# Where VectorE does the gate normalisation of a two-stage mixture kernel, and in which order it makes its first sums

### What does this kernel compute?

```python
def _moe2_ref(x, w_gate, w1, w2):
    N, D = x.shape                      # 2304, 512
    E = w_gate.shape[1]                 # 8
    logits = x @ w_gate
    logits = logits - logits.max()
    P = np.exp(logits)
    for _ in range(8):
        P /= P.sum(1, keepdims=True) + 1e-09
        P /= P.sum(0, keepdims=True) + 1e-09
        P *= N / E
    out = np.zeros((N, D))
    for e in range(E):
        h = np.maximum(x @ w1[e], 0.0)
        ye = h @ w2[e]
        out += P[:, e:e + 1] * ye
    return out
```

### What does the change do?

In the first pair the eight sums on VectorE are made in another order: S1 of both halves first, then S2, S3, S4 of the first half and S2 of the second, then the copy of the gate logits and their maximum (which stood before the addition of A12), then S3 and S4 of the second. The first layer of the next pair is divided: the half that stood with the other ahead of the third product stays there, the other goes behind it. The first row and column sum of the gates moves from before the addition of pair 1's A11 to behind pair 0's S3. Rounds 1 to 4 stand at (pair, product) (1, 1), (1, 4), (2, 1), (2, 4); the last four are done on VectorE at the ends of pairs 3 to 6, after the addition of S3, on column sums that TensorE makes ahead of S1 of the same pair. TensorE's small matmuls keep their number.

```diff
-    GATES_AT, MAX_AT, SHARE_AT, EXP_AT = (0, 1), (0, 2), (0, 4), (1, 0)
-    ROUND_AT = [(1, 4), (2, 1), (2, 4), (3, 2), (4, 0), (5, 0), (6, 0), (7, 0)]
-    UNSCALED = ROUND_AT[-1][0]
+    FIRST_MADE = (2, 6, 8, 7)
+    FIRST_PLAIN_READ, FIRST_HALF_READ = (4, 7), (5, 8)
+    GATES_AT, MAX_AT, SHARE_AT = (0, 2), (0, 2), (0, 4)
+    ROUND_AT = [(1, 1), (1, 4), (2, 1), (2, 4)]
+    END_ROUNDS = (3, 4, 5, 6)
+    SUMS_AT = ROUND_AT + [(p, S1) for p in END_ROUNDS]
+    UNSCALED = END_ROUNDS[-1] + 1
...
# TensorE
-                            pe.wait_ge(s_sum_ready, 8 * n + 4 * s - 4)
+                            pe.wait_ge(s_sum_ready, 8 * n + 4 * s - 4 if n > 1 else FIRST_HALF_READ[s])
...
-                if (p, k) in ROUND_AT:
-                    pe.wait_ge(gate_vec, 5 + ROUND_AT.index((p, k)))
+                if (p, k) in SUMS_AT:
+                    pe.wait_ge(gate_vec, 5 + SUMS_AT.index((p, k)))
...
+                if first and p - 1 in END_ROUNDS and at == 1:
+                    pe.wait_ge(sums_read, END_ROUNDS.index(p - 1) + 1)
+                if first and (p == 1 or p - 1 in END_ROUNDS) and at == 2:
+                    pe.wait_ge(gate_vec, 5 if p == 1 else 6 + SUMS_AT.index((p - 1, S1)))
...
-                        if ahead and at == (2 if first and p == 0 else 0):
+                        if first and p == 0 and at in (2, 3):
+                            hidden(e1, p1, parity1, at - 2, n1, before)
+                        if ahead and at == 0 and not (first and p == 0):
                             for s in range(2):
                                 hidden(e1, p1, parity1, s, n1, before)
...
# ScalarE
-                    act.wait_ge(s_sum_ready, 8 * n + 4 * s - 8 + 3)
+                    act.wait_ge(s_sum_ready, 8 * n + 4 * s - 8 + 3 if n > 1 else FIRST_PLAIN_READ[s])
...
-                act.wait_ge(s_sum_ready, 8 * n + 4 + (1, 2, 4, 3)[i])
+                act.wait_ge(s_sum_ready, 8 * n + 4 + (1, 2, 4, 3)[i] if n else FIRST_MADE[i])
...
# VectorE
+            def first_sums():
...
+                s1(0)
+                s1(1)
+                s2(0)
+                s3(0)
+                s4(0)
+                s2(1)
+                dve.wait_ge(gate_pe, 2)
+                link(dve.tensor_copy(kept, bank[bank_of(*GATES_AT)][:, 2 * P:2 * P + TILES * GATES].rearrange("p (t g) -> p t g", t=TILES)))
+                dve.tensor_reduce(one_stat[:, 0:1], kept, AX.XY, ALU.max).then_inc(gate_vec, 1)
+                s3(1)
+                s4(1)
...
-                if (p, k) == EXP_AT:
-                    dve.wait_ge(gate_act, 1)
-                    rows_then_columns(small)
...
+            def round_at_end(p):
+
+                small = bank[bank_of(p, S3)]
+                if p == 0:
+                    dve.wait_ge(gate_act, 1)
+                    rows_then_columns(small)
+                if p in END_ROUNDS:
+                    inv = small[:, 2 * P + GATES:2 * P + 2 * GATES]
+                    dve.reciprocal(inv, bank[bank_of(p, S1)][:, 2 * P:2 * P + GATES]).then_inc(sums_read, 1)
+                    dve.wait_ge(sums_read, END_ROUNDS.index(p) + 1)
+                    scaled = scale_columns(inv)
+                    if p == END_ROUNDS[-1]:
                         scaled.then_inc(gate_vec, 1)
                         dve.wait_ge(gate_vec, 5 + SINKHORN_ROUNDS)
                     else:
...
-            for s in range(2):
-                sums_first(0, 0, s, 0)
-                sums_second(0, 0, s, 0)
+            first_sums()
...
                         add_product(e, p, at, k, parity, first)
+                        if first and k == S3:
+                            round_at_end(p)
```

More of the change, by code:

```diff
@@ L134, in attention_then_two_moes @@
     assert MADE_ORDER[-1] == T3
+    FIRST_MADE = (2, 6, 8, 7)
+    FIRST_PLAIN_READ, FIRST_HALF_READ = (4, 7), (5, 8)
     PHASE = 112
-    GATES_AT, MAX_AT, SHARE_AT, EXP_AT = (0, 1), (0, 2), (0, 4), (1, 0)
-    ROUND_AT = [(1, 4), (2, 1), (2, 4), (3, 2), (4, 0), (5, 0), (6, 0), (7, 0)]
-    assert all(k in FRESH for _, k in [GATES_AT, MAX_AT, SHARE_AT, EXP_AT] + ROUND_AT)
-    assert len(ROUND_AT) == SINKHORN_ROUNDS
-    UNSCALED = ROUND_AT[-1][0]
-    assert ROUND_AT[-1][1] == 0
+    GATES_AT, MAX_AT, SHARE_AT = (0, 2), (0, 2), (0, 4)
+    ROUND_AT = [(1, 1), (1, 4), (2, 1), (2, 4)]
+    END_ROUNDS = (3, 4, 5, 6)
+    SUMS_AT = ROUND_AT + [(p, S1) for p in END_ROUNDS]
+    assert all(k in FRESH for _, k in [GATES_AT, MAX_AT, SHARE_AT] + SUMS_AT)
+    assert len(SUMS_AT) == SINKHORN_ROUNDS
+    UNSCALED = END_ROUNDS[-1] + 1
     SCALED_IN = {(0, 7): (0, 4), (1, 0): (4, 7), (1, 1): (7, 10), (1, 2): (10, 12), (1, 3): (12, 14)}
@@ L337, in attention_then_two_moes @@
         t3_rest_ready = sem("t3_rest_ready")
+        sums_read = sem("sums_read")
         t_lo_ready = sem("t_lo_ready")
@@ L1008, in gate_logits @@
                 for t in tiles:
-                    pe.matmul(to[:, 2 * P + t * GATES:2 * P + (t + 1) * GATES], c_stack[:, t * P:(t + 1) * P], gate_stack[:, :],
-                              start=True, stop=True)
+                    last = pe.matmul(to[:, 2 * P + t * GATES:2 * P + (t + 1) * GATES], c_stack[:, t * P:(t + 1) * P], gate_stack[:, :],
+                                     start=True, stop=True)
+                if tiles[-1] == TILES - 1:
+                    last.then_inc(gate_pe, 1)
             def fill_between(count):
@@ L1529, in _, with s1, s2, s3 @@
             kept = gates[:, 0:TILES, 0:GATES]
+            def first_sums():
+                halves = [slice(2 * s, 2 * s + 2) for s in range(2)]
+                def s1(s):
+                    dve.wait_ge(a2_copied, s + 1)
+                    dve.scalar_tensor_tensor(out=s_sum[:, 0, halves[s], :], in0=first_half(s)[:, :, 1, :], scalar=0.0,
+                                             in1=a_plain[:, s, 0, :, :], op0=ALU.max, op1=ALU.add).then_inc(s_sum_ready, 1)
+                def s2(s):
+                    dve.wait_ge(a11_copied, s + 1)
+                    dve.wait_ge(s_sum_ready, s + 1)
+                    dve.scalar_tensor_tensor(out=s_sum[:, 1, halves[s], :], in0=first_half(s)[:, :, 0, :], scalar=0.0,
+                                             in1=s_sum[:, 0, halves[s], :], op0=ALU.max, op1=ALU.subtract).then_inc(s_sum_ready, 1)
+                def s3(s):
+                    dve.scalar_tensor_tensor(out=s_sum[:, 3, halves[s], :], in0=first_half(s)[:, :, 1, :], scalar=0.0,
+                                             in1=a_plain[:, s, 1, :, :], op0=ALU.max, op1=ALU.subtract).then_inc(s_sum_ready, 1)
+                def s4(s):
+                    dve.wait_ge(s_sum_ready, 3 * s + 3)
+                    dve.scalar_tensor_tensor(out=s_sum[:, 2, halves[s], :], in0=second_half(s)[:, :, 0, :], scalar=0.0,
+                                             in1=s_sum[:, 1, halves[s], :], op0=ALU.max, op1=ALU.add).then_inc(s_sum_ready, 1)
+                s1(0)
[9 more added lines that the diff above has]
+                s4(1)
             def rows_then_columns(small):
@@ L1543, in gate_step @@
                 small = bank[bank_of(p, k)]
-                if (p, k) == GATES_AT:
-                    link(dve.tensor_copy(kept, small[:, 2 * P:2 * P + TILES * GATES].rearrange("p (t g) -> p t g", t=TILES)))
-                    dve.tensor_reduce(one_stat[:, 0:1], kept, AX.XY, ALU.max).then_inc(gate_vec, 1)
                 if (p, k) == MAX_AT:
@@ L1556, in gate_step, with scale_columns @@
                     link(dve.reciprocal(inv, small[:, 2 * P:2 * P + GATES]))
-                    scaled = dve.scalar_tensor_tensor(out=kept, in0=kept, scalar=float(N) / EXPERTS,
-                                                      in1=inv.unsqueeze(1).to_broadcast([P, TILES, GATES]), op0=ALU.mult, op1=ALU.mult)
-                    if (p, k) == ROUND_AT[-1]:
+                    link(scale_columns(inv))
+                    rows_then_columns(small)
+            def scale_columns(inv):
+                return dve.scalar_tensor_tensor(out=kept, in0=kept, scalar=float(N) / EXPERTS,
+                                                in1=inv.unsqueeze(1).to_broadcast([P, TILES, GATES]), op0=ALU.mult, op1=ALU.mult)
+            def round_at_end(p):
+                small = bank[bank_of(p, S3)]
+                if p == 0:
+                    dve.wait_ge(gate_act, 1)
+                    rows_then_columns(small)
+                if p in END_ROUNDS:
[4 more added lines that the diff above has]
+                    if p == END_ROUNDS[-1]:
                         scaled.then_inc(gate_vec, 1)
```

### What did one profiled run look like?

One profiled execution on the slowest core, in us unless ns is written; L12 is line 12 of the kernel. 1 busy time (PEld: TensorE's weight loads), 2 busy tenths in 40 slices (PEclk: granted clock), 3 DMA queues, 4 the chain that ended last, 5 costly groups with the idle time before them and its releaser, 6 DMA issues.

```text
span 969.3 us, 25655 instructions
## 1 busy us (share of the span) xinstructions
PE 949.4 (98%) x9736; PEld 891.9 (92%) x9736; DVE 727.6 (75%) x2023; ACT 563.4 (58%) x1372; POOL 617.2 (64%) x570
## 2 busy tenths in 40 slices
PE   6999999899999999999999999999999999999998
PEld 5777755699999999999999999999999999999998
DVE  7777856488886787678767876787678767876775
ACT  5777624445577666556655665566556655665442
POOL 5545420245877497749774978497849784978453
PEclk9999999999999999999999999999999999999999
DMA  6788789502002200220022002200220022001111
GB/s 206 259 286 296 278 301 401 225 2 88 1 2 88 88 1 2 89 88 2 1 89 88 2 1 88 88 2 1 88 88 2 1 88 89 1 1 45 45 45 66
DMA packets 36969, 87.71 MB, mean 90 GB/s; under 512 B 3056, under 2 KB 3056, under 8 KB 36848
## 3 DMA queue, kind: packets, MB, share of 16 engines
q1 hardware_dynamic: 36848, 86.07, 24.6%
HBM read 81.35 MB, written 4.72 MB: 89 GB/s over the span
## 4 chain that ended last, share of the span: by engine, by line
PE 88%; ACT 4%; DVE 3%; issue 2%; POOL 2%; DMA 1%; POOLq 0%; ACTq 0%; DVEq 0%
PE bank L989 23%; PE bank L991 23%; PE bank L993 23%; PE bank L947 7%; PE bank L874 2%; PE bank L663 2%; ACT scores L1054 2%; PE bank L930 2%; PE bank L711 2%; DMA late_raw<-slot_w_in 1%; PE bank L652 1%; PE bank L696 1%; PE bank L721 1%; POOL t_split L582 1%; PE bank L737 1%
## 5 line engine op out<-in xcount | busy, mean ns | idle before, releaser
L577 POOL TENSOR_TENSOR s_split<-s_sum,s_split 128x512 fp32r<-128x512 f32 x288 | 367.4, 1295 | 185.8 <-ACT s_split L1142 183.0
L1596 DVE SCALAR_TENSOR_TENSOR acc<-bank,gate_now,acc 128x256 f32<-128x256 f32 x441 | 222.4, 514 | 143.2 <-PE bank L993 142.5
L1142 ACT ACTIVATE s_split<-s_sum 128x512 fp32r<-128x512 f32 x288 | 181.5, 632 | 250.3 <-DVE s_sum L1507 136.2
L989 PE MATMUL bank<-t_split,s_split 128*128 128x256 f32 x1008 | 281.1, 279 | 0.3 <-DVE acc L1590 0.2
L991 PE MATMUL bank<-t_split,s_split 128*128 128x256 f32 x1008 | 278.9, 277 | 0.0
L993 PE MATMUL bank<-t_split,s_split 128*128 128x256 f32 x1008 | 278.9, 277 | 0.0
L989 PEld LDWEIGHTS bank<-t_split,s_split 128*128 128x128 f32 x1008 | 189.2, 188 | 4.4 <-issue 2.7
L993 PEld LDWEIGHTS bank<-t_split,s_split 128*128 128x128 f32 x1008 | 189.7, 188 | 0.0
L991 PEld LDWEIGHTS bank<-t_split,s_split 128*128 128x128 f32 x1008 | 189.2, 188 | 0.0
L989 PE MATMUL bank<-t_split,a 128*128 128x256 f32 x576 | 161.0, 279 | 0.3 <-DVE acc L1590 0.3
L991 PE MATMUL bank<-t_split,a 128*128 128x256 f32 x576 | 159.6, 277 | 0.0
(11 more groups left out here) (226 smaller groups left out, 1990.7 us busy)
## 6 DMA issues: line engine op xcount, KB each, us to landing
raw<-big_w_in SPq DMA_DIRECT2D x14, 2048.0 KB, 8.3
mid_raw<-slot_w_in SPq DMA_DIRECT2D x8, 1024.0 KB, 7.5
early_raw<-slot_w_in SPq DMA_DIRECT2D x8, 1024.0 KB, 9.8
ring_raw<-slot_w_in SPq DMA_DIRECT2D x7, 1024.0 KB, 7.2
late_raw<-slot_w_in SPq DMA_DIRECT2D x6, 1024.0 KB, 7.9
q_ring<-q_tiles SPq DMA_DIRECT2D x18, 256.0 KB, 5.2
k_ring<-k_tiles SPq DMA_DIRECT2D x18, 256.0 KB, 5.6
out_rows<-acc SPq DMA_DIRECT2D x18, 256.0 KB, 2.0
```

The costliest lines, as they stand in the source:

```text
L577: pool.tensor_tensor(s_split[:, i, 1, :, :], s_sum[:, i, :, :], s_split[:, i, 0, :, :].bitcast(F32), ALU.subtract)\
L989: pe.matmul(to, left[:, 0, f, :], t_place(parity, k, 0)[:, f, :], start=(f == 0 and k in FRESH), stop=False, skip_group_check=k not in FRESH)
L1142: act.activation(s_split[:, i, 0, :, :], s_sum[:, i, :, :], ACT.Copy).then_inc(s_hi_ready, 1)
L1596: done = dve.scalar_tensor_tensor(out=to, in0=got, scalar=gate, in1=to, op0=ALU.mult, op1=ALU.add)
```

### How fast was the old version?

| | before |
|---|---|
| median of 3 runs | 971.25 us (971.01 to 971.91) |
| profiled execution | 971.11 us, span 969.3 us |
| TensorE (PE) busy | 949.4 us, 98% |
| VectorE (DVE) busy | 727.6 us, 75% |
| ScalarE (ACT) busy | 563.4 us, 58% |
| GpSimd (POOL) busy | 617.2 us, 64% |
| chain that ended last | PE 88%, ACT 4%, DVE 3%, issue 2%, POOL 2% |

### Faster or slower?

About level: a run takes 0.18% less time than it did.

| | before | after |
|---|---|---|
| median of 18 runs each, same chips | 970.79 us (969.47 to 974.17) | 969.39 us (968.15 to 971.75) |
| profiled execution | 971.11 us, span 969.3 us | 969.32 us, span 967.5 us |
| TensorE busy | 949.4 us | 946.7 us |
| VectorE busy | 727.6 us | 728.2 us |

The ratio is 0.9982, with a 95% interval of 0.9976 to 0.9989: the change makes the kernel about 0.18% faster.

The account below looks back on a forecast made before the run. The prediction took TensorE to bound the kernel where the change acts. It summed 971.25 - 0.65 (first pair) - 0.1 (VectorE's lateness) to about 970.5 us, 8 times in 10 between 969.7 and 971.4, with 0.88 for within 0.2%.

Parts of the forecast that it names:

- The bound: Where the change acts, TensorE issues matmuls back to back; no matmul is removed, so only its idle time can be won.
- The first pair: Start of the last layer: both S1 sums first, half the first layer behind S1; 0.6 to 0.7 us saved.
- The other rounds: VectorE's first row sum and last rounds move into idle gaps: 0.1 to 0.3 us gained; pairs 1, 2 may cost 0.2 each.
- VectorE's idle time: Where the last rounds were said to move; counted within the 0.1 to 0.3 us for VectorE's lateness.
- The rival: TensorE waits at pair 1's second product and for pairs 1 and 2's additions, 0.5 to 1 us each; 973.3 us; slower: 0.04.
- The base: Time of the kernel before from which the forecast subtracted its savings: 971.25 us.

### Why was the prediction partly right and missed the size?

The main cause of the measured outcome, a ratio of 0.9982 (0.9976 to 0.9989), 1.7 us by the ratio and 1.4 us by the medians, is the move of the last four normalisation rounds from ahead of A11's addition in pairs 4 to 7 to behind S3's. With these four alone put back, pairs 4 to 7 took 44.55 us again, as before the change, in place of 42.71 (counted from A11 to A11, the starts of their first products), and the ratio to the kernel before was 0.9994 (0.9981 to 1.0007).

- **The bound.** Said: TensorE bounds the kernel there, no matmul goes away, and only its lost time can be won. Right: from pair 8 to the last product both kernels take 684.04 us; all differences lie in pairs 0 to 7.
- **The first pair.** Said: with both S1 sums first, and one half of the first layer behind S1, 0.6 to 0.7 us are saved on the path. Right: the pair takes 13.30 us in place of 13.93, and with the first pair alone put back it took 13.94. Counted from A11's start, ScalarE's first rounding began 2.01 us behind it in place of 3.09, the microsecond that was forecast, and the small matmul for the maximum, at 190.52 us, came last ahead of S1, as forecast.
- **The other rounds: the step that failed.** Said: TensorE's windows of the kernel before show it idle for 0.33 and 0.17 us, so VectorE's earlier rounds are worth 0.1 to 0.3 us, and the crowded pairs 1 and 2 can cost about 0.2 us each; 0.1 us net went into the sum, though by these figures the two costs would have left nothing. Measured: 1.65 us net, -1.85 in pairs 4 to 7, -0.84 in pair 3, +1.04 in pairs 1 and 2. The gain and the cost were both forecast far too small, and it is luck that they partly cancel. The gain was read from the wrong quantity. A window counts a matmul as busy for 0.28 us while the next one starts 0.113 us after it, so that a delay of up to about 0.17 us between two starts is hidden. Two windows over pairs 4 and 5 of the kernel before show TensorE busy all the time, while those pairs took 11.21 us where pair 8 took 10.51:

```profile
235.80:247.20 11.40, 11.40 (x98) 1.00 0.01 2
247.20:258.40 11.20, 11.20 (x97) 1.00 0.01 2
```

  The starts would have told: 0.70 us were lost in each of the pairs 4 to 6 and 0.42 in pair 7. In pairs 4 to 6 some 0.22 us of it is the small matmul itself, by what one more of them cost; the changed kernel pays that too, so its pairs take 10.73 us and not 10.51. The Trainium skill, Perfetto Trace Analysis, "Tensor Engine Instruction (MATMUL, LD_WEIGHTS)", says that the profiler estimates a matmul's end and does not observe it; the trace agrees, with 0.28 us durations on starts 0.113 us apart.
- **What the loss was made of.** The starts of the kernel before divide the 1.85 us in two, by estimate. About 0.7 us were waits: a round of 2 us on VectorE ahead of A11's addition pushed the additions behind it, and TensorE met them at the bounds to A22 and S3, with 0.1 to 0.2 us each in pairs 4, 5 and 6. About 1.0 us lay in matmuls that started 118 ns apart in place of 113: 0.2 us each in pairs 4 and 5, 0.3 in pair 6, and 0.35 in pair 7 (some 80 starts, each 4 to 5 ns longer), which had no wait at all. With VectorE's part of these rounds cut to its first step, and TensorE's small matmul left in place, 1.11 of the 1.85 us were won: the waits were gone and the cadence was 113 ns in pairs 5 and 7, but 118 ns in all of pairs 4 and 6, which holds most of the 0.73 us that were left. Another small matmul at the same place, in the changed kernel, didn't bring that cadence. So VectorE's lateness is shown for the waits; what sets the cadence, the larger part, stays open.
- **Pair 3.** One round stood ahead of S1's addition; now the pair's round stands at its end, and the pair takes 0.84 us less; this was in the forecast only as "VectorE's idle time". Before, S1's addition ended at 231.76 us and S4 started at 231.82, 0.45 us behind the last matmul before it in place of 0.11. In the run with the last four rounds put back, pair 3 had no round at all and took 10.65 us, 0.92 less than before. Of the 0.84 us some 0.15 is the small matmul ahead of pair 4's A11, which is no longer there.
- **The rival.** Said: TensorE waits at pair 1's second product for the exponential and the row sum, and for crowded additions in pairs 1 and 2, and the kernel takes 973.3 us. The wait was there: from A11 to A12 of pair 1 it is 1.81 us in place of 1.38, and from S3 to pair 2's A11 3.12 in place of 2.80; the pair takes 1.03 us more, of which some 0.2 us is a small matmul that now stands in this pair. So the mechanism was real, but it acted in pair 1 alone (pair 2 took 13.16 us in place of 13.15), and pairs 3 to 7 won back more; with the first pair put back it was the same (12.27 us), so that it comes from the rounds' new places in pair 1 and not from the new first pair. The exponential was no part of it: it ended at 199.06 us, before S3 was added.
- **The base.** The forecast started at 971.25 us, a median of three; 18 runs had 970.79. Of the 1.1 us between the forecast and 969.39 us that is 0.5; the rest is the failed step, whose 1.65 us in place of 0.1 the medians show only in part.

### What carries over to other kernels?

When an engine is pipelined, measure its lost time by the distance between starts of equal work in a disturbed and in a plain stretch, here 11.21 against 10.51 us for a pair, and not by idle time or busy share. Work of a helper engine that stands ahead of a result that frees a buffer can be paid by the engine that waits for the buffer, here in pieces of 0.1 to 0.2 us that the idle times don't show; put it behind the last such result of a period, where the helper would idle, and check that its own consumer doesn't come too soon, as in pair 1. A saving under 1 us in 970 is better read from the trace, from a fixed mark, as single runs spread over 3 us and more.

### What did the runs show of the hardware?

- TensorE streams equal matmuls of 256 columns in one of two cadences at a granted clock of 1.00: starts 113 ns apart or 118. In the kernel before with VectorE's part of the last four rounds cut, the slower one held for all 84 matmuls of pairs 4 and 6. In the kernel before, a start of 0.20 us in the stream of 118 ns was followed by 113 ns in pairs 4 and 5 and by 118 ns in pair 6, so that a gap doesn't always end it. The Trainium skill, TensorE: Matmul & The Clock Gate, "Back-to-back issue gap", gives 262 cycles for a matmul of 256 columns without its weight load, by estimate 109 ns at 2.4 GHz; here, with a weight load for each, 113 is the least seen in a long stream.
- One more small matmul of 8 columns, put in the stream, cost 0.22 us, and the first start behind it was followed by the next only after 0.20 us in place of 0.11.
- In the six traces most of the spread is made before the last layer: it began between 184.96 and 191.93 us, and the rest took 780.9 to 783.2 us. TensorE waits for weights there in every one of them (1.5 us and 0.7 to 1.1 us), and in one a stretch of 5 us at half the clock follows, 1.2 in place of 2.4 GHz. Windows of TensorE (length, busy, matmuls, granted clock, DMA share, GB/s) after, and of the kernel before with shortened rounds, whose last layer began at 186.61 and at 191.93 us:

```profile
175.00:180.00 5.00, 4.09 (x33) 1.00 0.87 354
180.00:185.00 5.00, 4.87 (x48) 1.00 0.42 143
```

```profile
175.00:180.00 5.00, 3.54 (x18) 0.66 1.04 423
180.00:185.00 5.00, 5.00 (x32) 0.50 0.09 34
185.00:190.00 5.00, 5.00 (x43) 0.81 0.38 99
```

  The profiled execution of the kernel before had a clock of 0.70 from 175 to 180 us and yet began the last layer 0.46 us earlier than the one after, so that this has no part in the gain.
